# Sparse-threshold attention: plain f32 scores in two row halves of the array, P times V in two column halves, threshold on GpSimd

## The chip, the cores and the metric

One core of one Trainium2 chip runs the whole program. The metric is the device time of one execution in microseconds, lower is better. The kernel before takes 1107.55 us, the median of 3 runs (1107.27 to 1108.48).

## The reference, cut to what matters

Attention over 4 batches of 8 heads, 576 tokens, head size 64; everything is float32. Scores more than tau below the largest of their row are dropped. Two feed-forward layers (512 to 2048 to 512, 2304 tokens) follow.

```python
scores = scale * np.matmul(q, k.transpose(0, 1, 3, 2))
thresh = np.max(scores, axis=-1, keepdims=True) - tau
scores = np.where(scores >= thresh, scores, -1000000000.0)
scores = scores - np.max(scores, axis=-1, keepdims=True)
attn = np.exp(scores)
attn = attn / (np.sum(attn, axis=-1, keepdims=True) + 1e-09)
out = np.matmul(attn, v)
# x = out, heads side by side: (2304, 512)
# layer 1: h = x @ w_in;  x = (h * clip(h + 3, 0, 6) / 6) @ w_out
# layer 2: h = x @ w_in2; x = (h - tanh(h)) @ w_out2
```

## The kernel before, in words

**Stages.** The first stage is attention, about 340 us; the feed-forward layers fill the rest and are not touched. The raw instruction streams of the five engines are written by hand, in order, with semaphores between them; there is no scheduler. Each engine's stream is a function called `pair(i, par, first, last)`, which `pairs` emits for 16 pairs of heads (a loop over most of them, the first and the last written out).

**Units.** A pair has 9 units (`STEPS`): a unit is 128 query rows of one head against all 576 keys. Units 0, 2, 4, 6 are of head a, 1, 3, 5, 7 of head b, and unit 8 (`TAIL_UNIT`) holds the last 64 queries of both. In step w the TensorE (PE) stream does four things in order: the scores of unit w+2 (`score`, L671), the transposes of the masked probabilities of unit w-1 (`turn_probs`, L652 to L656), and the product with V of unit w-2 (`times_v`, L680 to L688); in step 7 also the transposes of the previous pair's output (`turn_o`, L645).

**Scores before.** ScalarE (ACT) rounds q and k to a reduced float32 type (fp32r; `q_hi` L877, `k_hi` L881) and GpSimd (POOL) forms the rest (`q_lo` L527, `k_lo` L533). The 64 rows of q's high part and the 64 of its low part are stacked to 128 rows, k stands in both row halves, and a unit takes 4 matmuls: 2 halves of the keys (288 columns each), each against k's high and k's low part. The tail unit takes 8.

**P times V before.** A plain f32 matmul per 128 keys: the stationary operand is the transposed probabilities (128 x 128), the moving one V with a column of ones (65 columns). An even unit has 4, an odd one 4 and a fifth 130 columns wide that serves both heads' last 64 keys, the tail unit 5 of 130 columns.

**The other engines.** VectorE (DVE) in step w: `take_scores` of unit w+1 (L1056, PSUM to SBUF with the row minimum), `mask` of unit w (L1071), `threshold` of unit w+1 (L1063, a 128 x 1 addition), and, after odd units and the tail, `take_o` and once `invert`. ACT in step w: the copy of the transposed probabilities of unit w-1 (L897), then `exponentiate` of unit w+1 (L871), which waits for the mask of unit w because there is one `expo` buffer, then roundings of weights or of q and k. POOL holds every large operation back until the mask of its step is done (`behind_mask`), since the two engines slow each other. SyncE (SP) issues all DMAs in order: q and k of a head each as two copies, one for each row half.

Of the kernel before, what the change touches and what calls it, by code (L numbers as in the profile page):

```python
# [5 lines left out]
ALU = mybir.AluOpType  # L6
# [10 lines left out]
X_HI_STEPS = (4, 5)  # L17
PEELED = 3
# [10 lines left out]

Q_STEP, K_STEP = {0: 2, 4: 3}, {1: 2, 5: 3}  # L30


def program(nc, batches, qT, kT, v, tau, w1_in, w1_out, w2_in, w2_out, out):
# [34 lines left out]
    with ExitStack() as whole:  # L68
# [21 lines left out]
        with ExitStack() as stage:  # L90
            def sb(name, shape, dt=F32):
# [5 lines left out]
            q_raw = (sb("q_raw", [P, SEQ])[:], x_flat[:, 0:SEQ])  # L97
            k_raw = (sb("k_raw", [P, SEQ])[:], x_flat[:, SEQ:2 * SEQ])


            A_TAIL = FULL_KEYS
            B_TAIL = A_TAIL + 2 * TAIL
            QQ = 2 * SEQ + TAIL
            spare = (slot[:, 0].rearrange("p a e c -> p (a e c)"),
                     x_ops[:, 0:T4 - 1].rearrange("p n e t -> p (n e t)"))
            kk_hi = [t[:, 0:2 * SEQ].rearrange("p (h s) -> p h s", h=2) for t in spare]
            kk_lo = [t[:, 2 * SEQ:4 * SEQ].rearrange("p (h s) -> p h s", h=2) for t in spare]
            qq = [t[:, 4 * SEQ:4 * SEQ + QQ] for t in spare]
# [39 lines left out]
        q_loaded = [sem("q_loaded_a"), sem("q_loaded_b")]  # L148
        k_loaded = [sem("k_loaded_a"), sem("k_loaded_b")]
        v_loaded = [sem("v_loaded_even"), sem("v_loaded_odd")]  # L150
        q_hi_done, q_ready = sem("q_hi_done"), sem("q_ready")
        k_hi_done, k_ready = sem("k_hi_done"), sem("k_ready")
# [202 lines left out]
        def _(sp):  # L355
# [6 lines left out]
            def load_qk(n, parity):  # L362
                if not (isinstance(n, int) and n < 2):
                    sp.wait_ge(q_ready, n - 1)
                for half in halves:
                    sp.dma_start(q_raw[parity][half], plain(qT, n, slice(0, SEQ))).then_inc(q_loaded[parity], 16)  # L366
                if not (isinstance(n, int) and n < 2):
                    sp.wait_ge(k_ready, n - 1)
                for half in halves:
                    sp.dma_start(k_raw[parity][half], plain(kT, n, slice(0, SEQ))).then_inc(k_loaded[parity], 16)  # L370
# [84 lines left out]
            load_qk(1, 1)  # L455
# [5 lines left out]
            load_qk(2, 0)  # L461
            load_qk(3, 1)

            def pair(i, par, first, last):
                if last:
                    sp.wait_ge(k_ready, HEADS)
                    load_x(0)
                    sp.wait_ge(s_ready, UNITS * (PAIRS - 1))
                    load_slot(0)
# [4 lines left out]
                if not last:  # L474
                    if not first:
# [5 lines left out]
                if not (isinstance(i, int) and i + 2 >= PAIRS):  # L481
                    load_qk(2 * i + 4, 0)
                    load_qk(2 * i + 5, 1)
# [32 lines left out]
        def _(pool):  # L516
# [5 lines left out]
            def q_lo(n, parity, ring):  # L522

                pool.wait_ge(q_hi_done, n + 1)
                at = B_TAIL if parity else 0
                low = qq[ring][HD:P, at:at + SEQ]
                pool.tensor_tensor(low, q_raw[parity][HD:P, :], low.bitcast(F32), ALU.subtract).then_inc(q_ready, 1)  # L527

            def k_lo(n, parity, ring):

                pool.wait_ge(q_ready, n + 1)
                pool.wait_ge(k_hi_done, n + 1)
                pool.tensor_tensor(kk_lo[ring][:, parity, :], k_raw[parity], kk_hi[ring][:, parity, :].bitcast(F32),  # L533
                                   ALU.subtract).then_inc(k_ready, 1)

# [15 lines left out]
            pool.wait_ge(zeroed, 1)  # L551
            pool.wait_ge(ident_ready, 2)
            q_lo(0, 0, 0)
            pool.wait_ge(q_ready, 1)
            q_lo(1, 1, 0)
# [12 lines left out]
            def pair(i, par, first, last):  # L568
                raw = par == 0
                hi, lo = slot[:, 1 + par, 0, 0:4, :], slot[:, 1 + par, 1, 0:4, :]  # L570

                def behind_mask(w):
                    pool.wait_ge(masked, UNITS * i + w + 1)

                behind_mask(0)
                if first:
                    pool.wait_ge(q_ready, 2)
                sum_pair(pool, i, raw, 2 * (i - par))
                if not last:
                    behind_mask(1)  # L580
                    pool.wait_ge(s_summed, 2 * i + 2)
                    q_lo(2 * i + 2, 0, 1 - par)
                if not first:
                    behind_mask(2)
                    if not last:
                        pool.wait_ge(q_ready, 2 * i + 3)
                    normalize(i - 1, 1 - par)
                if last:
                    for n in range(2):
                        behind_mask(3 + n)  # L590
                        split_half(i, raw, lo, hi, n)
                    for n in range(2):
                        behind_mask(5 + n)
                        split_x(n)
                    behind_mask(7)
                    split_w1_out(i, par)
                else:
                    behind_mask(3)
                    k_lo(2 * i + 2, 0, 1 - par)
                    behind_mask(4)  # L600
                    split_half(i, raw, lo, hi, 0)
                    behind_mask(5)
                    pool.wait_ge(a_lo_done, 2 * i + 1)
                    q_lo(2 * i + 3, 1, 1 - par)
                    behind_mask(6)
                    pool.wait_ge(q_ready, 2 * i + 4)
                    k_lo(2 * i + 3, 1, 1 - par)
                    behind_mask(7)
                    split_half(i, raw, lo, hi, 1)
                    behind_mask(8)  # L610
                    split_w1_out(i, par)
# [28 lines left out]
        def _(pe):  # L640
# [18 lines left out]
            def score(w, par, ring):  # L659

                if w == TAIL_UNIT:
                    parts = ((0, A_TAIL), (1, A_TAIL + TAIL))
                elif w % 2 == 0:
                    parts = ((0, w // 2 * P),)
                else:
                    parts = ((1, B_TAIL + TAIL + w // 2 * P),)
                for h in range(2):
                    keys = slice(h * HALF, (h + 1) * HALF)
                    passes = [(kk, head, at) for head, at in parts for kk in (kk_hi[ring], kk_lo[ring])]
                    for n, (kk, head, at) in enumerate(passes):  # L670
                        last = pe.matmul(scores[:, (par + w) % 2, h, 0:HALF], qq[ring][:, at:at + P],  # L671
                                         kk[:, head, keys], start=(n == 0), stop=(n == len(passes) - 1))
                last.then_inc(s_ready, 1)

            def times_v(w, side, par):
                rows = lambda j: probsT[:, side, j * P:(j + 1) * P]
                if w == TAIL_UNIT:
                    for j in range(QB):
                        values = v_nat[:, par, 0:VPLAIN].rearrange("p (a c) -> p a c", a=2)[:, :, j * OW:(j + 1) * OW]
                        last = pe.matmul(out_ps, rows(j), values, start=(j == 0), stop=(j == QB - 1))  # L680
                else:
                    head = w % 2
                    for j in range(QB - 1):
                        at = head * VPLAIN + j * OW
                        last = pe.matmul(out_ps[:, head * OW:(head + 1) * OW], rows(j), v_nat[:, par, at:at + OW],  # L685
                                         start=(j == 0 and head == 0), stop=False, skip_group_check=True)
                    if head:
                        last = pe.matmul(out_ps, rows(QB - 1), v_nat[:, par, VBOTH:VBOTH + 2 * OW],  # L688
                                         start=False, stop=True, skip_group_check=True)
# [91 lines left out]
            for head in range(2):  # L781
                pe.wait_ge(q_ready, head + 1)
                pe.wait_ge(k_ready, head + 1)
# [8 lines left out]
            def pair(i, par, first, last):  # L792
                for w in range(STEPS):
                    if not (last and w >= STEPS - LEAD):
                        if w + LEAD >= UNITS:
                            head = w + LEAD - UNITS
                            pe.wait_ge(q_ready, 2 * i + 3 + head)
                            pe.wait_ge(k_ready, 2 * i + 3 + head)
                        pe.wait_ge(s_taken, UNITS * i + w + LEAD - 1)
                        if w + LEAD < UNITS:  # L800
                            score(w + LEAD, par, par)
                        else:
                            score(w + LEAD - UNITS, 1 - par, 1 - par)
                    if w == X_STEP and not first:
# [3 lines left out]
                    if not (first and w == 0):  # L808
# [4 lines left out]
                        if t_unit == TAIL_UNIT:  # L813
                            pe.wait_ge(probsT_ready, UNITS * j + TAIL_UNIT)
# [440 lines left out]
```

## Time and profile before

| | |
|---|---|
| median of 3 runs | 1107.55 us |
| profiled execution, own time | 1107.74 us |
| its span | 1105.9 us |
| PE / DVE / ACT / POOL busy in the span | 99% / 56% / 51% / 40% |
| granted TensorE clock | 1.00 |

The span runs from the first instruction to the last; 1.8 us lie around it. Busy time of PE is modelled, so 99% says that it always had something in flight, not that it ran at its peak. The shares are averages over the attention and the feed-forward stage.

### The profile page before, as it was taken

Reading aid. Unit: us, or ns where it says so; the run is one execution under the profiler, and the core shown is the slowest. Engines: PE = TensorE matmul, PEld = TensorE weight load, DVE = VectorE, ACT = ScalarE, POOL = GpSimd, SP = SyncE. Lnnn points to the kernel's source line nnn. Section 1 sums busy time; section 2 is a strip of 40 time slices with the busy share of each in tenths; the row PEclk is TensorE's granted clock in tenths of the full one; section 3 lists DMA queues with packets and bytes.
Section 4 is the critical chain, followed back from the end, with each engine's and each line's share of the span. In section 5 each row is a group of like instructions: output and inputs, shape, how many; then the busy total and the mean of one; then the engine's idle time right before and its main releaser. Section 6 shows DMA issues by size and latency. Waiting matters only on the chain.

```text
span 1105.9 us, 21270 instructions
## 1 busy us (share of the span) xinstructions
PE 1090.4 (99%) x7584; PEld 1010.5 (91%) x7584; DVE 618.8 (56%) x1383; ACT 559.8 (51%) x1025; POOL 446.5 (40%) x390
## 2 busy tenths in 40 slices
PE   5999999999999999999999999999999999999998
PEld 5999999999999989988899888998889988998887
DVE  6899999999973434533533645743533542543311
ACT  6888888888873433533434444532432432433322
POOL 3666666665643345335244354321222212212122
PEclk9999999999999999999999999999999999999999
DMA  6555655555467686687597598774564565465261
GB/s 184 200 179 158 204 169 190 178 167 188 154 222 269 258 308 243 218 324 257 187 336 255 194 367 283 260 277 155 200 229 181 189 223 198 163 228 192 88 223 59
DMA packets 81999, 236.61 MB, mean 214 GB/s; under 512 B 7424, under 2 KB 11520, under 8 KB 79872
## 3 DMA queue, kind: packets, MB, share of 16 engines
q1 hardware_dynamic: 81920, 235.56, 60.8%
q8 instruction: 49, 0.80, 0.3%
q14 instruction: 30, 0.25, 0.1%
HBM read 187.83 MB, written 47.71 MB: 213 GB/s over the span
## 4 chain that ended last, share of the span: by engine, by line
PE 98%; DVE 0%; SPq 0%; DMA 0%; issue 0%; ACT 0%; DVEq 0%; ACTq 0%
PE h_ps L719 29%; PE y_ps L769 18%; PE y_ps L773 18%; PE turned L685 10%; PE scores L671 8%; PE turned L652 6%; PE h_ps L746 4%; PE turned L680 2%; PE turned L688 2%; PE turned L645 1%; PE turned L656 1%; DMA consts<-tau_dram 0%; SPq L370 0%; SPq L366 0%; DVE probs L1071 0%; PE turned L654 0%
## 5 line engine op out<-in xcount | busy, mean ns | idle before, releaser
L620 POOL TENSOR_TENSOR g_lo<-g,g_hi 128x512 fp32r<-128x512 f32 (+1 forms) x160 | 186.8, 1189 | 509.8 <-ACT g_hi L983 509.8
L719 PEld LDWEIGHTS h_ps<-x_ops,slot 128*128 128x128 f32 x2688 | 338.9, 191 | 11.5
L719 PE MATMUL h_ps<-x_ops,slot 128*128 128x256 f32 x2688 | 342.1, 282 | 0.0
L1071 DVE SCALAR_TENSOR_TENSOR probs<-probs,thresh,expo 128x576 f32<-128x576 f32 x144 | 147.1, 1022 | 9.0 <-ACT expo L871 1.7
L871 ACT ACTIVATE expo<-probs,neg_max 128x576 f32<-128x576 f32 x144 | 111.8, 776 | 36.0 <-DVE probs L1071 28.5
L685 PE MATMUL turned<-v_nat,probsT 128*128 128x65 f32 x1024 | 128.7, 269 | 0.0
L685 PEld LDWEIGHTS turned<-v_nat,probsT 128*128 128x128 f32 x1024 | 124.4, 192 | 0.2
L769 PE MATMUL y_ps<-g_hi,wout_hi 128*128 128x512 f32 (+1 forms) x320 | 119.3, 373 | 0.0
L769 PE MATMUL y_ps<-g_hi,wout_lo 128*128 128x512 f32 (+1 forms) x320 | 119.2, 373 | 0.0
L769 PE MATMUL y_ps<-g_lo,wout_hi 128*128 128x512 f32 (+1 forms) x320 | 118.9, 372 | 0.0
L1132 DVE TENSOR_TENSOR u<-h_ps,c 128x256 f32<-128x256 f32 x64 | 27.2, 425 | 162.5 <-PE h_ps L719 156.5
L1056 DVE TENSOR_SCALAR_CACHE_REDUCE probs<-scores,consts 128x576 f32<-128x576 f32 x144 | 116.1, 806 | 1.3 <-PE scores L671 0.8
L773 PE MATMUL y_ps<-wout_hi,g_hi 128*128 128x512 f32 x288 | 114.2, 397 | 0.0
L773 PE MATMUL y_ps<-wout_lo,g_hi 128*128 128x512 f32 x288 | 113.7, 395 | 0.0
L773 PE MATMUL y_ps<-wout_hi,g_lo 128*128 128x512 f32 x288 | 113.2, 393 | 0.0
L976 ACT ACTIVATE g<-h_ps 128x256 f32<-128x256 f32 x48 | 18.4, 383 | 181.3 <-PE h_ps L719 151.9
L897 ACT ACTIVATE probsT<-turned 128x512 f32<-128x512 f32 (+1 forms) x144 | 93.1, 647 | 17.1 <-PE turned L654 9.2
L983 ACT ACTIVATE g_hi<-g 128x512 fp32r<-128x512 f32 (+1 forms) x160 | 87.0, 582 | 23.5 <-DVE g L1138 12.8
L1132 DVE TENSOR_TENSOR cs<-h_ps,u 128x256 f32<-128x256 f32 x192 | 80.9, 422 | 31.4 <-PE h_ps L719 30.6
L974 ACT ACTIVATE g<-h_ps,consts 128x256 f32<-128x256 f32 x48 | 22.8, 476 | 147.6 <-PE h_ps L719 127.8
L1140 DVE TENSOR_TENSOR g<-h_ps,g 128x256 f32<-128x256 f32 x48 | 20.4, 425 | 120.7 <-ACT g L976 120.7
L652 PE MATMUL turned<-ident,probs 128*128 128x128 f32 x576 | 87.4, 274 | 0.5 <-DVE probs L1071 0.5
(101 smaller groups left out, 1661.9 us busy)
## 6 DMA issues: line engine op xcount, KB each, us to landing
slot<-ws SPq DMA_DIRECT2D x80, 1024.0 KB, 5.3
slot<-ws SPq DMA_DIRECT2D x64, 768.0 KB, 7.1
ws<-slot SPq DMA_DIRECT2D x16, 1024.0 KB, 4.7
ws<-prep SPq DMA_DIRECT2D x16, 1024.0 KB, 9.8
v_nat<-v_dram SPq DMA_DIRECT2D x16, 520.0 KB, 3.7
w_block<-w_in_dram SPq DMA_DIRECT2D x32, 256.0 KB, 4.9
wout_raw<-w_out_dram SPq DMA_DIRECT2D x32, 256.0 KB, 4.4
q_raw<-qT_dram SPq DMA_DIRECT2D x32, 144.0 KB, 4.1
```

The lines of the kernel that those rows point to most:

```text
L620: pool.tensor_tensor(g_lo[:, q % 2, fi, 0:width], g[:, fi, 0:width], g_hi[:, q % 2, fi, 0:width].bitcast(F32), ALU.subtract).then_inc(g_lo ...
L652: last = pe.transpose(to[:, j * P:(j + 1) * P], probs_at(w, at, at + P), ident[:])
L671: last = pe.matmul(scores[:, (par + w) % 2, h, 0:HALF], qq[ring][:, at:at + P], kk[:, head, keys], start=(n == 0), stop=(n == len(passes) ...
L685: last = pe.matmul(out_ps[:, head * OW:(head + 1) * OW], rows(j), v_nat[:, par, at:at + OW], start=(j == 0 and head == 0), stop=False, ski ...
L719: last = pe.matmul(h_ps[:, bank, 0:HALF_T], slot[:, q % 3, wp, a, kb * P:(kb + 1) * P], x_ops[:, b, xp, kb * HALF_T:(kb + 1) * HALF_T], st ...
L769: last = pe.matmul(y_ps[:, b, 0:width], w[:, f, b * P:(b + 1) * P], gg[:, q % 2, fi, 0:width], start=(first and n == 0), stop=(end and n = ...
L773: last = pe.matmul(y_ps[:, b, :], gg[:, q % 2, fi, b * P:(b + 1) * P], w[:, f, :], start=(first and n == 0), stop=(end and n == 2))
L871: act.activation(expo[:], probs_at(w, 0, SEQ), ACT.Exp, bias=neg_max[:, side:side + 1], scale=-1.0).then_inc(exp_done, 1)
L897: act.activation(probsT[:, side, 0:width], turned_of(w)[:, 0:width], ACT.Copy).then_inc(probsT_ready, 1)
L1056: dve.tensor_scalar(probs_at(w, 0, SEQ).rearrange("p (a b) -> p a b", a=2), scores[:, side, :, 0:HALF], neg_scale, None, ALU.mult, ALU.min ...
L1071: dve.scalar_tensor_tensor(p, p, thresh[:, side:side + 1], expo[:], ALU.is_le, ALU.mult).then_inc(masked, 1)
L1132: dve.tensor_tensor(out, bank(source), left, ALU.add).then_inc(summed, 1)
```

## The change

- `q_hi`, `k_hi`, `q_lo`, `k_lo`, the stacked operands and DVE's two subtractions at the start are gone. `score` reads q and k as loaded. A unit takes 2 plain f32 matmuls of 64 rows each: the first 288 keys in array rows 0 to 63, the others in rows 64 to 127. The tail unit takes 4, one for each quarter of the array.
- `times_v` splits each matmul in two by queries: 64 of them in the left column half, 64 in the right. That doubles their number.
- `threshold` moves from DVE to POOL, as a tensor addition, ahead of the step's large operation. POOL's remaining operations stand in steps 0, 2, 4, 6 and 8 (last pair: 0, 2, 3 to 7).
- q and k of a whole pair are loaded in one go of 8 DMAs at the top of the SP stream of the pair before, into buffers of their own; the wait is for the scores of the pair before that. PE waits for the DMA instead of the split.
- In step 6 PE does the transposes first and the scores of the tail unit after them.

```diff
             def score(w, par, ring):
                 for h in range(2):
-                    passes = [(kk, head, at) for head, at in parts for kk in (kk_hi[ring], kk_lo[ring])]
-                    for n, (kk, head, at) in enumerate(passes):
-                        last = pe.matmul(scores[:, (par + w) % 2, h, 0:HALF], qq[ring][:, at:at + P],
-                                         kk[:, head, keys], start=(n == 0), stop=(n == len(passes) - 1))
+                    rows, keys = slice(h * HD, (h + 1) * HD), slice(h * HALF, (h + 1) * HALF)
+                    if w == TAIL_UNIT:
+                        for head in range(2):
+                            at = 0 if head else FULL_KEYS
+                            last = pe.matmul(scores[head * TAIL:(head + 1) * TAIL, (par + w) % 2, h, 0:HALF],
+                                             q_raw[ring][head][rows, at:at + TAIL], k_raw[ring][head][rows, keys],
+                                             start=True, stop=True, tile_position=(h * HD, head * TAIL))
+                    else:
+                        head = w % 2
+                        at = w // 2 * P + (TAIL if head else 0)
+                        last = pe.matmul(scores[:, (par + w) % 2, h, 0:HALF], q_raw[ring][head][rows, at:at + P],
+                                         k_raw[ring][head][rows, keys], start=True, stop=True,
+                                         tile_position=(h * HD, 0))
             def times_v(w, side, par):
+                for turn in range(QB if w == TAIL_UNIT or w % 2 else QB - 1):
+                    for side_of in range(2):
+                        queries = slice(side_of * TAIL, (side_of + 1) * TAIL)
...
+                        last = pe.matmul(out_ps[queries, to:to + width], rows(turn)[:, queries],
+                                         v_nat[:, par, at:at + width], start=first, stop=end,
+                                         tile_position=(0, side_of * TAIL), skip_group_check=True)
             # PE, pair(): step w
+                    if w + LEAD != TAIL_UNIT:
+                        scores_ahead()
...
                         turn_probs(t_unit)
+                    if w + LEAD == TAIL_UNIT:
+                        scores_ahead()
             # POOL
+            def threshold(unit, side):
+                pool.wait_ge(s_taken, unit + 1)
+                if not (isinstance(unit, int) and unit < 2):
+                    pool.wait_ge(masked, unit - 1)
+                pool.tensor_tensor(thresh[:, side:side + 1], neg_max[:, side:side + 1], tau_abs, ALU.add
+                                   ).then_inc(thresh_ready, 1)
             # SP
+            def load_qk(j, par):
+                if not (isinstance(j, int) and j < 2):
+                    sp.wait_ge(s_ready, UNITS * (j - 1))
+                for head in range(2):
+                    for half in halves:
+                        for to, dram in ((q_raw, qT), (k_raw, kT)):
...
+                            sp.dma_start(to[par][head][half], src).then_inc(qk_loaded[par][head], 16)
```

## Rows read from the trace of the kernel before

**Rows 1.** Page, part 1: busy time by engine.

```profile
PE 1090.4 (99%) x7584; PEld 1010.5 (91%) x7584; DVE 618.8 (56%) x1383; ACT 559.8 (51%) x1025; POOL 446.5 (40%) x390
```

**Rows 2.** Windows view; busy us (instructions) by engine; second row is one head pair.

```profile
100.00:200.00 100.00, 100.00 (x849) 98.50 (x848) 93.99 (x222) 85.08 (x142) 61.90 (x51) 1.00 0.56 181
205.44:225.26 19.82, 19.82 (x170) 19.54 (x169) 18.58 (x45) 16.88 (x28) 12.20 (x10) 1.00 0.51 167
```

**Rows 3.** Chain of waits, 200 to 226 us: start us, us, what.

```profile
205.44 0.59 PE scores L671 x4
206.03 0.55 PE turned L645 x5
...
208.67 0.44 PE turned L652 x4
209.11 0.11 PE turned L656
209.22 0.84 PE turned L685 x8
...
212.04 0.28 PE turned L688 x2
212.31 0.53 PE scores L671 x4
...
213.28 1.12 PE turned L680 x10
...
216.31 0.74 PE scores L671 x4
217.05 0.59 PE turned L652 x4
...
222.82 1.05 PE scores L671 x8
...
225.26 0.58 PE scores L671 x4
```

**Rows 4.** Groups of PE by shape: busy us, mean ns, whole span.

```profile
L685 PE MATMUL turned<-v_nat,probsT 128*128 128x65 f32 x1024 | 128.7, 269 | 0.0
```

**Rows 5.** Timeline, 204 to 220 us: start us, us, engine, line, operation, idle before.

```profile
206.38 1.15 DVE L1071 SCALAR_TENSOR_TENSOR probs<-probs,thresh,expo 128x576 f32<-128x576 f32 x1
...
207.63 0.60 ACT L897 ACTIVATE probsT<-turned 128x512 f32<-128x512 f32 x1
...
208.13 0.77 ACT L871 ACTIVATE expo<-probs,neg_max 128x576 f32<-128x576 f32 x1
...
209.11 0.81 DVE L1071 SCALAR_TENSOR_TENSOR probs<-probs,thresh,expo 128x576 f32<-128x576 f32 x1
...
214.30 0.20 DVE L1063 TENSOR_SCALAR thresh<-neg_max,consts 128x1 f32<-128x1 f32 x1
...
216.12 0.81 DVE L1071 SCALAR_TENSOR_TENSOR probs<-probs,thresh,expo 128x576 f32<-128x576 f32 x1
...
217.01 1.26 POOL L540 TENSOR_TENSOR o_raw<-o_raw,inv_sum 128x640 f32<-128x640 f32 x1 [0.99 <-DVE probs L1071]
...
217.91 0.98 DVE L1071 SCALAR_TENSOR_TENSOR probs<-probs,thresh,expo 128x576 f32<-128x576 f32 x1
...
218.98 0.78 ACT L871 ACTIVATE expo<-probs,neg_max 128x576 f32<-128x576 f32 x1 [0.17 <-DVE probs L1071]
...
219.86 1.13 DVE L1071 SCALAR_TENSOR_TENSOR probs<-probs,thresh,expo 128x576 f32<-128x576 f32 x1
```

**Rows 6.** Timeline of the start, 0 to 13 us.

```profile
5.65 0.68 ACT L881 ACTIVATE slot<-k_raw 128x576 fp32r<-128x576 f32 x1 [0.69 <-DMA k_raw<-kT_dram]
...
9.69 0.14 DVE L1048 TENSOR_SCALAR consts<-consts 128x1 f32<-128x1 f32 x1
...
12.11 0.82 DVE L1056 TENSOR_SCALAR_CACHE_REDUCE probs<-scores,consts 128x576 f32<-128x576 f32 x1 [0.81 <-PE scores L671]
```

**Rows 7.** Chain of waits, 310 to 350 us: first contraction of the feed-forward.

```profile
340.38 5.66 PE y_ps L769 x48
```

More of the change, by code:

```diff
@@ L17 @@
 X_HI_STEPS = (4, 5)
+SUM_STEP, NORM_STEP = 0, 2
+LO_STEPS, OUT_LO_STEP = (4, 6), 8
+LAST_LO_STEPS, X_LO_STEPS, LAST_OUT_LO_STEP = (3, 4), (5, 6), 7
 PEELED = 3
@@ L96, in program @@
             x_flat = x_raw[:].rearrange("p k t -> p (k t)")
[L97 to L108, printed above, removed]
+            t_flat = t_sum[:].rearrange("p k t -> p (k t)")
+            q_raw, k_raw = [], []
+            for name, spare in (("q_even", x_flat), ("q_odd", t_flat)):
+                k_a, q_b, k_b = (spare[:, n * SEQ:(n + 1) * SEQ] for n in range(3))
+                q_raw.append((sb(name, [P, SEQ])[:], q_b))
+                k_raw.append((k_a, k_b))
             v_nat = sb("v_nat", [P, 2, VBOTH + 2 * OW])
@@ L360, in _ @@
             halves = (slice(0, HD), slice(HD, P))
[L362 to L370, printed above, removed]
+            def load_qk(j, par):
[4 more added lines that the diff above has]
+                        for to, dram in ((q_raw, qT), (k_raw, kT)):
+                            of_pair = dram.rearrange("(i h) d s -> h i d s", h=2)[head]
+                            src = of_pair[j] if isinstance(j, int) else                                 of_pair[bass.ds(j, 1)].rearrange("o d s -> (o d) s")
+                            sp.dma_start(to[par][head][half], src).then_inc(qk_loaded[par][head], 16)
             def load_v(i, par):
@@ L573, in behind_mask @@
                     pool.wait_ge(masked, UNITS * i + w + 1)
[L575 to L611, printed above, removed]
+                for w in range(STEPS):
+                    if not (last and w == STEPS - 1):
+                        threshold(UNITS * i + w + 1, (par + w + 1) % 2)
+                    if w == SUM_STEP:
+                        behind_mask(w)
+                        sum_pair(pool, i, raw, 2 * (i - par))
+                    if w == NORM_STEP and not first:
+                        behind_mask(w)
+                        normalize(i - 1, 1 - par)
+                    lo_steps = LAST_LO_STEPS if last else LO_STEPS
+                    if w in lo_steps:
+                        behind_mask(w)
+                        split_half(i, raw, lo, hi, lo_steps.index(w))
+                    if last and w in X_LO_STEPS:
+                        behind_mask(w)
+                        split_x(X_LO_STEPS.index(w))
+                    if w == (LAST_OUT_LO_STEP if last else OUT_LO_STEP):
+                        behind_mask(w)
+                        split_w1_out(i, par)
@@ L676, in times_v @@
                 rows = lambda j: probsT[:, side, j * P:(j + 1) * P]
[L677 to L689, printed above, removed]
+                for turn in range(QB if w == TAIL_UNIT or w % 2 else QB - 1):
+                    for side_of in range(2):
+                        queries = slice(side_of * TAIL, (side_of + 1) * TAIL)
+                        if w == TAIL_UNIT:
+                            at, width, to = (side_of * QB + turn) * OW, OW, side_of * OW
+                            first, end = turn == 0, turn == QB - 1
+                        elif turn < QB - 1:
+                            at, width, to = w % 2 * VPLAIN + turn * OW, OW, w % 2 * OW
+                            first, end = turn == 0 and w % 2 == 0, False
+                        else:
+                            at, width, to = VBOTH, 2 * OW, 0
+                            first, end = False, True
+                        last = pe.matmul(out_ps[queries, to:to + width], rows(turn)[:, queries],
+                                         v_nat[:, par, at:at + width], start=first, stop=end,
+                                         tile_position=(0, side_of * TAIL), skip_group_check=True)
                 last.then_inc(o_ready, 1)
@@ L793, in pair, with scores_ahead @@
                 for w in range(STEPS):
-                    if not (last and w >= STEPS - LEAD):
+                    def scores_ahead():
+                        if last and w >= STEPS - LEAD:
+                            return
                         if w + LEAD >= UNITS:
                             head = w + LEAD - UNITS
-                            pe.wait_ge(q_ready, 2 * i + 3 + head)
-                            pe.wait_ge(k_ready, 2 * i + 3 + head)
-                        pe.wait_ge(s_taken, UNITS * i + w + LEAD - 1)
+                            pe.wait_ge(qk_loaded[1 - par][head], 32 * (i + par) + 64)
+                        if w + LEAD != TAIL_UNIT:
+                            pe.wait_ge(s_taken, UNITS * i + w + LEAD - 1)
                         if w + LEAD < UNITS:
@@ L901, in _ @@
             act.activation(expo[:, 0:1], one_col, ACT.Exp).then_inc(table_loaded, 1)
-            for head in range(2):
-                q_hi(head, head, 0)
-                k_hi(head, head, 0)
             exponentiate(0, 0, 0)
@@ L908, in pair @@
                 for w in range(STEPS):
-                    q_head = Q_STEP.get(w) if not last else None
-                    k_head = K_STEP.get(w) if not last else None
                     if w == X_STEP and not first:
@@ L916, in pair @@
                         exponentiate(UNITS * i + w + 1, (w + 1) % UNITS, (par + w + 1) % 2)
-                    if q_head:
-                        if not first:
-                            act.wait_ge(s_ready, UNITS * i)
-                        q_hi(2 * i + q_head, q_head % 2, 1 - par)
-                    if k_head:
-                        k_hi(2 * i + k_head, k_head % 2, 1 - par)
                     if w in HI_STEPS:
@@ L1039, in _ @@
             dve.memset(o_raw[:, :, QB - 1], 1.0)
-            for ring in range(2):
-                dve.memset(qq[ring][:, A_TAIL + TAIL:B_TAIL].bitcast(mybir.dt.uint32), 0)
             dve.memset(one_col, 1.0)
@@ L1058, in take_scores @@
                                   accum_out=neg_max[:, side:side + 1]).then_inc(s_taken, 1)
-            def threshold(unit, side):
-                dve.wait_ge(s_taken, unit + 1)
-                dve.tensor_scalar(thresh[:, side:side + 1], neg_max[:, side:side + 1], tau_abs, None,
-                                  ALU.add).then_inc(thresh_ready, 1)
             def mask(unit, w, side):
@@ L1094, in invert @@
                 dve.reciprocal(inv_sum[:], inv_sum[:]).then_inc(inv_ready, 1)
-            for head in range(2):
-                dve.wait_ge(k_hi_done, head + 1)
-                dve.tensor_tensor(kk_lo[0][:, head, :], k_raw[head], kk_hi[0][:, head, :].bitcast(F32), ALU.subtract
-                                  ).then_inc(k_ready, 1)
             take_scores(0, 0, 0, True)
-            threshold(0, 0)
             def pair(i, par, first, last):
@@ L1110, in pair @@
                     mask(unit, w, side)
-                    if more:
-                        threshold(unit + 1, 1 - side)
                     if not (first and w < 2):
```

53 lines of the change are left out of this document (9 added, 44 removed).

## The prediction, on record before the result was known

> **What bounds the kernel now.** I read the page's busy times first [rows 1]: PE is in flight 99% of the span. The average hides the stages, so next the windows [rows 2]: in attention PE is busy all 100 of 100 us, but DVE is too for 93.99, ACT for 85.08. So PE sets the pace and another engine is only some per cent behind. The chain of waits says what PE's time is made of. From one pair's first scores, 205.44, to the next pair's, 225.26 [rows 3], are 19.82 us, all of it PE:
>
> - scores: 9 pieces, seven of 0.53 to 0.59, one of 0.74, the tail unit's 1.05: 5.7 us
> - transposes: 9 pieces of 4 (0.44, one 0.59), 5 single ones of 0.11, the 0.55 of the output: 5.2 us
> - P times V: 8 x 0.84 + 4 x 0.28 + 1.12 = 8.96 us.
>
> The last term is the odd one. 512 matmuls at L685 leave 1024 records [rows 4], so a plain f32 matmul is two records. Eight of them take 0.84, 0.105 us each; at L680 ten take 1.12, 0.112 each, with twice the columns (130 against 65) [rows 3]. Half the columns cost nearly the same, and so does a transpose (0.11), so what they share, the load of 128 x 128 weights, sets the time of the 65-column ones. The 130-column ones run at their streaming, 0.86 ns a column; 65 columns stream in 0.056.
>
> Attention ends where the feed-forward's contraction starts, at 340.38 [rows 7]. From there the 765 us are PE work that the change does not touch; I take them as unchanged.
>
> **The change, part by part.** *Scores.* A 288-column f32 matmul should stream two records of 288 x 0.86 = 0.248 us, 0.496. If the two row halves run wholly side by side, a unit is 0.50. If PE keeps the order of its records, the second record of the first half shares time only with the first of the second half: 3 x 0.248 = 0.74. One after the other is 0.99. The trace has no matmul in a part of the array; I take 0.6, nearest to the present 0.53 to 0.59, and 0.9 for the tail (0.50 to 1.24): 8 x 0.6 + 0.9 = 5.7, no change. Ends per pair: 4.5 and 9.9.
>
> *P times V.* If the load goes by columns, a half needs 0.053 and streams 0.056, and both sides run together, staggered by one record: 0.112 a matmul of before, 0.056 more at the end. Even units 4 x 0.112 + 0.056 = 0.50, odd ones 0.22 more for the 130-column turn, 0.73 (rounded up), tail 5 x 0.112 + 0.056 = 0.62. Pair: 4 x 0.50 + 4 x 0.73 + 0.62 = 5.54, that is 3.4 less. At the other end: the sides go one after the other, and all stays at 8.96 plus a second 130-column turn for each odd unit, 0.9: 9.9. No record pair of load and matmul in the trace is closer than 0.105; if that were a floor per record whatever its size, the doubled number would cost up to 17.9. I take 5.54.
>
> *Changes of array shape.* Each unit now goes from row halves (scores) to the whole array (transposes) to column halves (P times V): 3 a unit, 27 a pair. Nothing in the trace shows one. Below: 0. A row for a load that nothing hides is the first group of transposes after a stall, 0.59 against 0.44 [rows 3]: 0.15. If the array also empties first, up to the matmul's 0.27 from start to end [rows 4] plus that 0.15 less the normal 0.11: 0.3. I take 0.05, since a shape change need not stop the load of the part of the array that is idle: 1.35 a pair.
>
> The Trainium skill bears on that choice: its page "TensorEngine Tiling (Array Packing)", section "Tiling Modes", says that changing the tiling mode, not just the tile, drains TensorE. By it the price would be the upper one and the change a loss, the second rival below. No row of this trace can test it.
>
> PE per pair: 5.7 + 5.2 + 5.54 + 1.35 = 17.8 us, 2.0 less.
>
> *The loop between DVE and ACT.* It is the next bound. A mask ends at 218.89; the exponential starts 0.09 later, takes 0.78, and the next mask starts at 219.86: 0.97 from mask to mask, since `expo` is one buffer [rows 5]. The scores' take of 0.8 fits in that gap, so DVE's own threshold is mostly covered already: taking it away gains on DVE only where DVE is the later of the two. It was 0.20, about 0.12 net of overlap, and it is later where copies stand in the gap: the tail's step, where the threshold starts at 214.30 as a mask ends (214.37) and the next mask at 216.12, has a gap of 1.75 and gets 1.63. In step 6 ACT writes the output and the exponential comes late, 0.6 after its mask: gap 1.58 (207.53 to 209.11). So 7 x 0.97 + 1.63 + 1.58 = 10.0 us of gaps.
>
> The masks: 0.81 alone (209.11, 216.12), 0.98 when POOL's 1.26 us operation overlaps it by 0.36 (217.01 to 218.27), 1.13 to 1.15 behind POOL's longer ones [rows 5]. Before, 7 or 8 of the 9 were lengthened; now POOL has work in 5 steps: 4 x 0.81 + 4 x 0.98 + 1.13 = 8.3. Loop: 18.3. ACT has a rounding (0.68 at most [rows 6]) and a copy (0.60 [rows 5]) between two exponentials in three more steps, where a gap of 0.19 and a mask of 0.81 to 0.98 leave 1.0 to 1.2; 0.1 each, I add 0.3: 18.6 us. That is above PE's 17.8, so it decides: 19.82 - 18.6 = 1.2 a pair, 16 x 1.2 = 19.5 us.
>
> *Threshold on POOL.* POOL's large operation starts 0.1 after a mask and ends by 1.5; the following threshold is needed only when the mask two units on can start, 0.97 + 0.81 + 0.97 = 2.75 after. 1.2 us stay for a 128 x 1 addition that takes DVE 0.2. Cost 0; if it took 1.3 like POOL's large ones, 0.1 a unit would show. *ACT's and POOL's dropped splits* free engines that were not the bound; their worth is in the mask term above. *q and k loads*: the same bytes and 8 DMAs a pair, asked for a pair ahead (some 18 us), and the V and weight loads queued behind them on SP are wanted a pair later: 0, and there are at least 10 us of cover. *The tail's scores after the transposes* come 0.45 later with two units of lead: 0.
>
> *Start.* Before, k was rounded from 5.65 on, DVE split it after tau's constants (9.69), and the first take was at 12.11 [rows 6]. Now the scores are ready before tau; the take follows the constants at 9.9: 2.2 us.
>
> Sum: 1107.74 - 19.5 - 2.2 = 1086.0 us against the profiled execution's own time, which is 0.2 above the median of the runs; I say 1086.
>
> **Rivals.** *PE stays the bound, but is shorter.* Records in strict order and nothing else wrong: scores 8 x 0.74 + 1.24 = 7.2 instead of 5.7, PE 19.3: 16 x 0.5 + 2.2 = 10 less, 1097 (1090 to 1104). For it: the chain shows PE's pieces strictly one behind the other. Against: none of them had another part of the array to go to.
>
> *Each change of shape empties the array (slower).* Place: in front of the transposes, of P times V and of the scores. At 0.2, between the two upper prices: 16.45 + 27 x 0.2 = 21.9 a pair, 2.1 more: 1107.7 + 33.6 - 2.2 = 1139. It turns the sign from (19.96 - 16.45) / 27 = 0.13 us a change on (19.96 is the pair of before with the start's gain spread over it). For it: the 0.15 that a stall already exposes. Against: a load for an idle part could run ahead.
>
> *The column halves go one after the other (slower).* P times V 9.9 instead of 5.54: PE 22.2, 1107.7 + 38 - 2.2 = 1143. It is what happens if loads, which set the time of these matmuls, share one path.
>
> *POOL's threshold comes late.* Only above 1.2 us; each 0.1 beyond that is 0.1 x 144 = 14 us: about 1120.
>
> *The pieces cancel*: PE at 19.96 a pair, 1107 to 1108.
>
> **How the numbers follow.** The loop decides (1078 to 1090): 0.44, and that is the forecast. PE stays the bound (1090 to 1104): 0.22. Within 0.2% of before, which is about what a measurement of this kernel can tell from no change (2.2 us): 0.05. Array emptied: 0.17; columns one by one: 0.09; late threshold: 0.03. Faster 0.66, same 0.05, slower 0.29. The range for 8 in 10: below, PE fast and masks wholly free of POOL (9 x 0.81, 1.0 less a pair, of which ACT would let through about 0.7) gives 1074; above, it takes in the drain at the price of a stall's exposed load and a little more, 1136. The likeliest case's own range is 1074 to 1096.
>
> **What would show it.** Right: in the chain of a pair, PE no longer has all; mask, exponential, mask alternate, and PE's idle time is released by DVE's mask. Eight records of P times V span 0.5 instead of 0.84, the scores' group about 0.6. The pair is 18.6 us long. Masks split into 4 near 0.81 and 5 near 1.0 to 1.1. Thresholds on POOL land more than 1 us before their mask. First take near 9.9. Wrong: a chain that is still all PE, with gaps between the last record of one kind and the first of the next (drain), weight loads of the two column sides end to end (one path), or a pair above 19.8 us; and a feed-forward stage of another length than 765 us.

## The result: 1097.4 us, 0.9% faster, half of what was forecast

The changed kernel takes 1097.4 us, the median of 4 runs (1097.18 to 1098.33), against 1108.0 for the kernel before in the same comparison: ratio 0.9908, interval 0.9893 to 0.9923. Measured again with the last group of experiments it took 1097.92 (0.9914, 0.9898 to 0.9931). Forecast were 1086 with a range of 1074 to 1136: the sign and the range held, the size did not (10.6 us gained, 21.7 forecast, bounds 1074 to 1096 for the likeliest case alone, which it missed).

The page of the changed kernel, busy time by engine, answers to [rows 1]:

```profile
PE 1079.9 (99%) x8896; PEld 906.2 (83%) x8896; DVE 592.0 (54%) x1235; ACT 524.3 (48%) x961; POOL 442.6 (40%) x472
```

The windows cut at the first contraction of the feed-forward (columns as in [rows 2]):

```profile
0.00:329.83 329.83, 318.32 (x4074) 218.36 (x4075) 270.73 (x569) 240.20 (x393) 193.46 (x250) 1.00 0.64 190
329.83:1095.40 765.57, 761.56 (x4825) 687.81 (x4823) 321.27 (x667) 284.10 (x568) 249.12 (x223) 1.00 0.63 227
100.00:200.00 100.00, 98.64 (x1293) 67.00 (x1287) 87.69 (x179) 76.02 (x125) 60.53 (x78) 1.00 0.62 182
```

Attention ends at 329.83 instead of 340.38 [rows 7], 10.55 us earlier; the rest is 765.57 us, against 1105.9 - 340.38 = 765.52. The whole gain lies in attention. In the third row PE still has something in flight for 98.64 of 100 us, with half as many records again (1293 for 849), VectorE fell from 93.99 to 87.69 and ScalarE from 85.08 to 76.02 [rows 2].

The chain of waits, from the scores of one pair (217.42) to those of the next (236.84): start us, us, what. It answers to [rows 3].

```profile
216.15 0.65 PE scores L626 x8
216.80 0.62 PE turned L651 x16
217.42 0.69 PE scores L632 x4
218.10 0.69 PE turned L605 x5
218.80 0.44 PE turned L612 x4
219.23 0.84 PE turned L651 x20
...
222.76 0.59 PE turned L612 x4
...
225.57 0.73 PE turned L651 x20
...
228.13 0.74 DVE probs L1015
...
228.96 0.79 ACT expo L843
...
229.84 0.99 DVE probs L1015
...
231.59 0.28 ACT slot L910
...
232.11 0.56 ACT probsT L860
...
236.84 0.69 PE scores L632 x4
```

Two things are to be seen. First, what PE's pieces cost: row-half scores 0.69 (0.53 to 0.59 before), transposes 0.59 (0.44), P times V of even units 0.62 (0.84), of odd ones 0.84 (1.12), of the tail 0.73 (1.12), the tail's scores 0.65 (1.05). The transposes did not change, but cost 0.15 more. Only where one group of transposes follows another, at 218.80 after the output's, are they still 0.44. Second, the chain is PE's from 217.42 to 227.7 and then, for 7 us, goes from mask to exponential to mask, with ScalarE's rounding and copy between (231.59, 232.11). PE and the loop take turns as the bound.

Summed over a pair, PE has 8 x 0.69 + 0.65 = 6.2 of scores, 9 x 0.59 - 0.15 + 0.55 + 0.69 = 6.4 of transposes and 4 x 0.62 + 4 x 0.84 + 0.73 = 6.6 of P times V: 19.1 us. The pair is 19.4 long: 19.42 here, and 19.35 on average over the three of the starts 43.59, 62.84, 82.24 and 101.63 of the output's transposes.

### The profile page after: what moved, and what is told of

Same layout as the page of the kernel before. It is cut to its first block, busy times and chain, and to the rows that moved or that the text cites. A ratio compares the mean times of both kernels' runs of the same rounds, so it can differ in the third digit from the quotient of the medians.

```text
span 1095.4 us, 23756 instructions
## 1 busy us (share of the span) xinstructions
PE 1079.9 (99%) x8896; PEld 906.2 (83%) x8896; DVE 592.0 (54%) x1235; ACT 524.3 (48%) x961; POOL 442.6 (40%) x472
## 4 chain that ended last, share of the span: by engine, by line
PE 88%; DVE 5%; ACT 4%; issue 2%; SPq 0%; DMA 0%; DVEq 0%; ACTq 0%
PE h_ps L683 29%; PE y_ps L733 18%; PE y_ps L737 18%; PE turned L651 5%; PE scores L632 5%; PE turned L612 5%; PE h_ps L710 4%; DVE probs L1015 4%; ACT expo L843 2%; PE turned L605 1%; PE scores L626 1%; ACT probsT L860 1%; ACT slot L910 0%; DVE probs L1006 0%; PE turned L616 0%
## 5 line engine op out<-in xcount | busy, mean ns | idle before, releaser
L683 PEld LDWEIGHTS h_ps<-x_ops,slot 128*128 128x128 f32 x2688 | 339.0, 191 | 11.4
L1015 DVE SCALAR_TENSOR_TENSOR probs<-probs,thresh,expo 128x576 f32<-128x576 f32 x144 | 135.8, 943 | 18.6 <-ACT expo L843 16.9
L529 POOL TENSOR_TENSOR thresh<-neg_max,consts 128x1 f32<-128x1 f32 x144 | 87.8, 610 | 99.8 <-DVE probs L1006 99.8
L651 PE MATMUL turned<-v_nat,probsT 128*64 128x65 f32 (+1 forms) x2624 | 115.1, 232 | 0.0
L651 PEld LDWEIGHTS turned<-v_nat,probsT 128*64 128x64 f32 x2624 | 88.2, 137 | 28.5 <-issue 28.2
L612 PEld LDWEIGHTS turned<-ident,probs 128*128 128x128 f32 x576 | 61.4, 141 | 50.9 <-issue 30.4
L612 PE MATMUL turned<-ident,probs 128*128 128x128 f32 x576 | 94.0, 286 | 3.6 <-DVE probs L1015 3.0
```

Of the source, the lines that this page charges most:

```text
L529: pool.tensor_tensor(thresh[:, side:side + 1], neg_max[:, side:side + 1], tau_abs, ALU.add).then_inc(thresh_ready, 1)
L612: last = pe.transpose(to[:, j * P:(j + 1) * P], probs_at(w, at, at + P), ident[:])
L651: last = pe.matmul(out_ps[queries, to:to + width], rows(turn)[:, queries], v_nat[:, par, at:at + width], start=first, stop=end, tile_posit ...
L683: last = pe.matmul(h_ps[:, bank, 0:HALF_T], slot[:, q % 3, wp, a, kb * P:(kb + 1) * P], x_ops[:, b, xp, kb * HALF_T:(kb + 1) * HALF_T], st ...
L1015: dve.scalar_tensor_tensor(p, p, thresh[:, side:side + 1], expo[:], ALU.is_le, ALU.mult).then_inc(masked, 1)
```

## The experiments

**What one array shape costs, and a change of it.** A kernel of its own, with TensorE alone, built from the calls of `score`, `times_v` and `turn_probs`; each kind 12 times on end and then in turn:

```diff
+            for _ in range(REP):
+                s_rows()
+                turns()
+                v_cols()
```

> A kernel of its own that leaves out the attention and the feed-forward: TensorE runs groups of the sizes of this kernel, 12 of each, first one kind on end (4 transposes; 4 whole P-times-V matmuls; the same in two column halves; one column half alone; scores in two row halves; one row half alone; the tail's four quarters), then kinds in turn. Theory A (each change of array shape costs, the halves run side by side): on end, the column halves take 0.45 us a group (whole 0.42 x 2 = 0.84), one half alone also 0.45, two row halves 0.50 and one alone 0.50, quarters 0.50; in turn, each change of shape adds 0.15 to 0.19, so transposes + column halves 0.44 + 0.45 + 2 x 0.16 = 1.2, and row halves + transposes + column halves 1.39 + 0.48 = 1.87; whole matmuls and transposes in turn add nothing, 1.28. Theory B (a change is free, the halves overlap badly): column halves on end 0.6, one alone 0.45, row halves on end 0.69, one alone 0.50; in turn nothing is added to these, 0.44 + 0.69 + 0.6 = 1.73 for all three, 1.05 for transposes + column halves.

Its chain of waits (L60 transposes, L64 whole P times V, L69 column halves, L76 row halves, L83 quarters):

```profile
34.68 5.24 PE ps L60 x48
39.92 10.67 PE ps L64 x96
50.59 11.35 PE ps L69 x288
61.93 11.83 PE ps L76 x72
73.77 5.98 PE ps L83 x96
...
121.68 0.62 PE ps L69 x16
122.30 0.59 PE ps L60 x4
...
135.54 0.69 PE ps L76 x4
...
166.45 0.65 PE ps L83 x8
```

On end: transposes 5.24 / 12 = 0.44, whole P times V 10.67 / 12 = 0.89, column halves, both or one alone, 11.35 / 24 = 0.47, row halves, both or one alone, 11.83 / 24 = 0.49, quarters 5.98 / 12 = 0.50. For the column halves two windows of the same length tell both sides from one (after the times: the length, PE busy and weight loads busy, with instruction counts; those under way at an edge are counted too):

```profile
51.00:55.67 4.67, 4.67 (x168) 4.67 (x165) 0.00 (x0) 1.00 0.01 4
57.00:61.67 4.67, 4.67 (x84) 4.67 (x83) 0.00 (x0) 1.00 0.00 0
```

In 4.67 us both sides together make 165 weight loads, and one side alone makes 83, half as many. Both are ten groups (of 16 and of 8 loads), 0.47 us each. So two halves cost what one does: they run wholly side by side. In turn, each group grows by a fixed amount: transposes 0.59 (+0.15), column halves 0.62 (+0.15), row halves 0.69 (+0.20), quarters 0.65 (+0.15). For transposes, column halves and row halves it is the same behind each shape that was tried in front of them; quarters follow only column halves here. Whole matmuls and transposes in turn cost nothing extra (0.84 and 0.44). These are to the hundredth the pieces of the changed kernel's chain. Theory A holds, B (poor overlap, free change) falls.

**P times V whole again** (`times_v` of the kernel before in the changed one):

```diff
-                    for side_of in range(2):
...
+                        last = pe.matmul(out_ps[:, head * OW:(head + 1) * OW], rows(j), v_nat[:, par, at:at + OW],
```

> The changed kernel with P times V as before, whole matmuls on 128 x 128 weights. Both theories: a pair's P times V goes from 6.57 back to 8.96 us, PE 21.5 a pair, 16 x 2.1 us more than the changed kernel: about 1131. Theory A also says that no load is exposed between transposes and P times V (the chain's groups are 0.84 again, not more) while the one before the scores and the one before the transposes stay (0.69 and 0.59).

1131.41 us (1.0214, 1.0197 to 1.0231). The chain (start us, us, what) is all PE, with the old pieces of P times V:

```profile
201.06 0.59 PE turned L612 x4
...
201.75 0.84 PE turned L647 x8
202.59 0.69 PE scores L632 x4
```

Column halves are worth 34 us here, and without them the rest of the change loses 24 against the kernel before: it pays for two changes of shape a unit, 9 x (0.15 + 0.20) = 3.1 us a pair, and gets back some 1.3 on PE (scores of 4.4 instead of 5.7, worked out below). That is 1.8 a pair more by the sum; its pair is 21.5 long (the chain's starts 197.43 and 218.94), 1.7 more, and 16 x 1.7 less the earlier start of 2.6 is the 24.

**Column halves alone in the kernel before** (the diff's `times_v`, nothing else).

```diff
+                        last = pe.matmul(out_ps[queries, to:to + width], rows(turn)[:, queries],
+                                         v_nat[:, par, at:at + width], start=first, stop=end,
+                                         tile_position=(0, side_of * TAIL), skip_group_check=True)
```

> The kernel before with P times V in column halves and nothing else. Theory A: P times V 6.57 instead of 8.96, and nine times 0.15 in front of the scores, which now follow another shape: PE 18.8 a pair, so that the loop between VectorE and ScalarE (its splits of q and k and the threshold still there, 19.0 to 19.6) decides: 1095 to 1104 us. Theory B: PE 17.4, loop the same, and the scores' groups stay 0.53 to 0.58 in the chain instead of 0.68 to 0.73.

1103.17 us (0.9965, 0.9951 to 0.9979), in theory A's range. The scores grew from 0.53 to 0.73 in the chain, by the change of shape, and then the loop decides:

```profile
207.37 0.73 PE scores L671 x4
...
213.87 0.74 DVE probs L1073
214.70 0.79 ACT expo L873
...
217.61 1.07 DVE probs L1073
218.76 0.79 ACT expo L873
```

A pair is 19.7 us (output transposes at 203.50 and 223.21). So 4 of the 10 us come from this part alone. Of the other 6, some 2.3 are the earlier start (VectorE's first take is at 11.79 here, at 9.50 in the changed kernel). The rest comes with the plain scores and what goes with them; on PE they gain next to nothing once the changes of shape are paid, so it is likely the work they take off ScalarE, GpSimd and VectorE, but no run separates these.

**The threshold back on VectorE.**

```diff
-                pool.tensor_tensor(thresh[:, side:side + 1], neg_max[:, side:side + 1], tau_abs, ALU.add
+                dve.tensor_scalar(thresh[:, side:side + 1], neg_max[:, side:side + 1], tau_abs, None,
```

> The changed kernel with the threshold back on VectorE, nothing else. If the loop between mask and exponential decides in part of each pair and the 0.12 us of the threshold comes on top where copies stand in the gap: 0.1 to 0.5 a pair, 1099 to 1105 us. If PE's order alone sets the time (19.1 of 19.35 us a pair), nothing changes: 1097 to 1098.

1098.29 us (0.9917, 0.9901 to 0.9934), against 1097.4 and 1097.9 for the changed kernel: no difference that these runs can tell. In its trace the feed-forward's first contraction starts 0.9 us later (330.70 for 329.83). The moved threshold brings at most 1 us.

**The loop without PE in its way** (one turn of P times V instead of 4 or 5; the rest of that product is left out).

```diff
-                for turn in range(QB if w == TAIL_UNIT or w % 2 else QB - 1):
+                for turn in range(1):
```

> The changed kernel with only the first of the 4 or 5 turns of each P times V, so most of that product is left out (its output is not attention). PE falls to about 15 us a pair, and what remains is the loop of VectorE, ScalarE and GpSimd alone. The prediction's floor of 18.6 a pair gives 1085 us; a floor of 19.1 or more gives 1093 or more and says that the loop was under-sized too.

1088.11 us (0.9818, 0.9801 to 0.9834). A pair is 19.0 and 18.5 us (output transposes at 194.05, 213.07, 231.55), 18.75 on average: the floor of 18.6 that the prediction worked out was right to 0.15. (The granted clock is 0.98 and 0.99 between 100 and 300 us of this run, so its whole time says less than these two pairs.)

> The same with most of P times V left out, and the threshold back on VectorE: what the threshold on GpSimd is worth when PE is out of the way. As predicted (0.12 in the one step where VectorE is late): 2 us above the run with little V and the threshold on GpSimd. If VectorE's queue is late in all steps with copies (5 a pair): 5 x 0.12 x 16 = 10 us above.

That one, with the edit of the threshold's experiment besides, is inconclusive: 1099.52, but from 1089.97 to 1103.83 in 8 runs, and the granted clock of its profiled execution is not that of the others (0.98 and 0.99 in the same windows of the run before). Its windows, columns as in [rows 2]:

```profile
100.00:200.00 100.00, 89.42 (x595) 52.37 (x593) 87.93 (x216) 70.92 (x118) 31.31 (x29) 0.83 0.60 182
200.00:300.00 100.00, 88.11 (x609) 52.01 (x602) 88.98 (x220) 72.08 (x120) 32.57 (x30) 0.86 0.60 177
```

PE is busy 89 and 88 of 100 us and the granted clock is 0.83 and 0.86 of full speed on average: part of the time it was at the lower of its two levels (1.2 and 2.4 GHz). The timeline shows both in row-half scores (here 0.76 is the full-speed group, to the end of its last record):

```profile
126.69 0.76 PE L619 MATMUL scores<-x_raw,q_even 64*128 64x288 f32 x4
...
129.71 1.33 PE L619 MATMUL scores<-x_raw 64*128 64x288 f32 x4 [0.78 <-DVE probs L993]
```

The two executions with a clock near full, 0.998 and 0.997, took 1089.97 and 1090.36; the one of the run before at 0.998 took 1087.23. That is some 3 us for the threshold, nearer the 2 expected than the 10, but from three executions: what it is worth when PE is out of the way stays open.

**Two expo buffers in the changed kernel** (an exponential waits for the mask before the last one).

```diff
-            expo = sb("expo", [P, SEQ])
+            expo = sb("expo", [P, 2, SEQ])
...
-                    act.wait_ge(masked, unit)
-                act.activation(expo[:], probs_at(w, 0, SEQ), ACT.Exp, bias=neg_max[:, side:side + 1],
+                    act.wait_ge(masked, unit - 1)
+                act.activation(expo[:, side], probs_at(w, 0, SEQ), ACT.Exp, bias=neg_max[:, side:side + 1],
```

> The changed kernel in its own order with two expo buffers. If what is left between PE's 19.1 of work and the 19.35 us of a pair is the mask-exponential loop: 0.2 a pair, 1094 us. If PE's order alone decides, 1097.

> The changed kernel itself once more, on the same chip as the others of this group: 1096 to 1098.

1096.02 us (0.9893, 0.9877 to 0.9910) beside 1097.92 for the changed kernel in the same group: 1.4 to 1.9 less, a pair 19.26 (198.78, 218.03, 237.30). That lies between the two times expected, 1094 and 1097. It has the best median of the kernels that leave nothing out, though its interval and the changed kernel's overlap. With the loop opened the pair comes nearly down to PE's 19.1, so PE's work is what is left.

**Fewer changes of shape, by order.** Every second step turned round, so that like kinds meet: 18 changes a pair instead of 27. (In a step that is turned round, the scores of unit 7 also wait for one take more.)

```diff
+                    if forward:
+                        scores_ahead()
+                        turns()
+                        values()
+                    else:
+                        values()
+                        turns()
+                        scores_ahead()
```

> The changed kernel with TensorE's order turned round in every second step: scores, transposes, P times V; then P times V, transposes, scores. Two like kinds meet, so 18 changes of shape a pair instead of 27. Theory A (each change costs 0.15 to 0.19): PE's own work falls from 19.1 to 17.7 us a pair; what is left of it depends on the loop between mask and exponential: if its floor is the 18.6 of the prediction, 0.7 a pair, 1086 us; if the floor is above 19.1, nothing, 1095 to 1098. Theory B (a free change): 1097.

> The kernel of the last one with two expo buffers, so that an exponential no longer waits for the mask before it. If the loop is the bound once PE's order is turned round, this opens it: PE 17.7 and VectorE's own work (9 takes of about 0.8, masks of 0.81 to 1.1, 1.9 of copies, 17.8 a pair) decide: 1072 to 1080 us. If the loop is no bound, the same time as the last one within 2 us.

Both 1113.77 us (1.0051), 16 slower than the changed kernel. Misses on both sides. Where like kinds meet, the change of shape is indeed saved (8 score records in 1.17 instead of 2 x 0.69), but the order makes PE wait. The chain:

```profile
203.69 1.17 PE scores L633 x8
...
205.45 0.86 PE turned L652 x20
...
206.34 0.30 DVE o_raw L1040
...
206.68 0.69 PE turned L652 x16
...
219.59 0.71 ACT probsT L872
```

After an odd unit's product (205.45) the even one (206.68) may not write the shared PSUM region until VectorE has copied it out (206.34).

With the forward order in every even step of a pair that copy stands between two products only once a pair:

```diff
-                    forward = (par + w) % 2 == FORWARD
+                    forward = w % 2 == 0
```

> The turned-round order again, but with the forward order in every even step of a pair, so that the two P times V products that meet are always head a's and then head b's of the same rows, between which no output has to be copied. 19 changes of shape a pair. Theory A (the copy of the output, 0.3 us and its waits between two products that share one PSUM region, is what made the first turned-round order lose): that wait goes; PE 17.9, the loop's floor of 18.7 decides, 1087 to 1092. Theory C (late scores and the copy of the probabilities stall it just as much): 1097 to 1110.

> The same with two expo buffers. Theory A: the mask-exponential loop is open, PE 17.9 and VectorE 17.8 a pair: 1075 to 1084 us. Theory C: as the last one within 2 us.

1106.61 (0.9992, 0.9983 to 1.0002) and 1104.97 (0.9973, 0.9963 to 0.9983): in theory C's range for both. The edit did not take the copy out everywhere, though its expectation says so: unit 7, the last odd one, and the tail unit still meet, with the copy between them, as the chain shows (start us, us, what):

```profile
210.74 0.29 DVE o_raw L1039
...
211.07 0.80 PE turned L651 x20
```

So theory A was tested only in part. With the other copies out of the way 7 of the 16 us came back. The waits between 100 and 300 us (engine, line, waited for: us in total, times, longest):

```profile
DVE probs L1017 <- PE scores L632: 14.0, 24, 1.0
DVE probs L1026 <- ACT expo L854: 13.0, 41, 0.5
PEld turned L651 <- ACT probsT L871: 12.6, 33, 0.8
```

VectorE waits for late scores (14.0 us), PE for the copy of the probabilities (12.6). The same query on the changed kernel has neither row. The likely reason, by the order of the steps, is that the kind that used to stand in between and hid these was moved away. Saving a change of shape by 0.2 us does not pay for such a gap.

## Why the prediction was wrong, step by step

- *PE sets the pace, VectorE and ScalarE are close behind*: right. *Loads of 128 x 128 weights set the time of the 65-column products*: right; halving the columns nearly halved the group (0.89 to 0.47 on end). But 0.105 a record was an average with an early first one: on end it is 0.89 / 8 = 0.11, the same as for 130 columns, so whether those are set by streaming, as the prediction took it, or by the load too stays open.
- *Changes of array shape, 0.05 each, 1.35 a pair*: **the step that failed**. The traces show 0.15 in front of the transposes, 0.15 in front of column halves, 0.20 (0.15 for quarters) in front of scores: 9 x 0.15 + 9 x 0.15 + 8 x 0.20 + 0.15 = 4.45 a pair. The row that the prediction had in hand as a middle end, 0.15 for a load that nothing hides, was the right one, and the argument for going below it, that an idle part could be loaded ahead, does not hold. In the changed kernel the weight loads (PEld) are not ahead: they stand idle for 0.17 us in front of the column halves and of the row halves, and the new shape's first matmul starts within 0.01 us of its first load, as the timeline shows (start us, us, engine, line, operation, idle before):

```profile
206.10 0.67 PEld L651 LDWEIGHTS turned<-v_nat,probsT 128*64 128x64 f32 x20 [0.17 <-issue]
206.11 0.80 PE L651 MATMUL turned<-v_nat,probsT 128*64 128x65 f32 x20
...
210.95 0.30 PEld L632 LDWEIGHTS scores<-x_raw,q_even 64*128 64x128 f32 x4 [0.17 <-issue]
```

  The Trainium skill says that changing the tiling mode drains TensorE ("TensorEngine Tiling (Array Packing)", "Tiling Modes"). The traces agree in that each change costs, and that no load of the new shape runs ahead (an empty array in between they do not show directly); the price is 0.15 to 0.20 us, not the 0.3 that the prediction worked out for it.
- *Scores 0.6 (5.7 a pair), P times V 5.54*: too high by 1.3 and 0.3. The halves run wholly side by side, and four quarters' first records start within 0.02 us of each other (216.08 to 216.10), so PE does not hold one part back for another: scores 6.17 - 1.75 = 4.4, P times V 6.57 - 1.35 = 5.2 without the changes of shape. Two errors of opposite sign: 3.1 too little and 1.6 (with 0.15 of the transposes 1.75) too much, 17.8 against 19.1. So that the sign held is in part luck: with only the price of a change put right the prediction's own sum would have been 17.8 + 3.1 = 20.9 a pair, longer than the 19.82 of before, and the forecast slower.
- *The loop decides at 18.6*: the floor is 18.75, but PE at 19.1 lies above it. *The larger of two sums is the pair*: not quite. Either bound holds for some steps, and the pair is 19.4; two expo buffers gave back about 0.1 of that 0.3.
- *Threshold on GpSimd costs nothing*: right, though it was slower than thought. The timeline, VectorE's mask and GpSimd's additions:

```profile
208.64 0.81 DVE L1015 SCALAR_TENSOR_TENSOR probs<-probs,thresh,expo 128x576 f32<-128x576 f32 x1
...
208.80 0.70 POOL L529 TENSOR_TENSOR thresh<-neg_max,consts 128x1 f32<-128x1 f32 x1 [1.74 <-DVE probs L1006]
...
212.38 0.84 DVE L1015 SCALAR_TENSOR_TENSOR probs<-probs,thresh,expo 128x576 f32<-128x576 f32 x1
212.42 0.19 POOL L529 TENSOR_TENSOR thresh<-neg_max,consts 128x1 f32<-128x1 f32 x1 [0.97 <-DVE probs L1006]
```

  It takes 0.19 where no mask runs or one began at most 0.05 before it (212.42, mask from 212.38); where a mask is further under way, it ends with the mask (208.64 + 0.81 = 209.45, 208.80 + 0.70 = 209.50). Over 144 of them the mean is 0.61, and a mask waited for one once, 0.7 us at the start. *The masks get shorter*: right, 0.94 on average for 1.02, as GpSimd works beside 5 of 9.
- *Start 2.2 us*: the first take is at 9.50 instead of 12.11 [rows 6], 2.6. *Feed-forward unchanged, loads covered*: right.
- The rival "PE stays the bound, but is shorter" (1090 to 1104, 0.22) is what happened, by another cause than it named: not the order of the records, but the changes of shape. Of "each change of shape empties the array" the place was right, and 0.13 as the point where the sign turns was too low, because the other terms were smaller than taken: with those measured it is (19.96 - 4.4 - 5.05 - 5.2) / 27 = 0.2 (scores, transposes 6.4 - 1.35, P times V).

The miss of 11.4 us is 0.75 a pair, 19.35 for 18.6, times 16 = 12, less the 0.4 that the start gave beyond its 2.2.

## What to carry to other kernels

Splitting the array pays when weight loads set the time, and the halves come for the price of one; but count the changes of shape and charge each with an exposed weight load, which a trace shows wherever the engine starts after a stall. When two bounds are within some per cent of each other, neither sum need be the time (19.1 and 18.75 gave 19.4 here): look which one is later in each step. Reordering to save changes of shape must leave in place the work that hides another engine's copy.

## What was not expected of the hardware

- The price of a change depends on what follows it, not on what went before: +0.15 for 128 x 128 transposes, column halves and quarters, +0.20 for row halves and for the whole-array scores of the kernel before (0.53 to 0.73). The chain's pieces rest on modelled ends of matmuls, but the starts of single records in the kernel of array shapes agree. The first record of a new shape comes 0.09 us later than another one of the old shape would, whatever the old shape was (0.20 after transposes that are 0.11 apart, 0.15 after column halves 0.06 apart, 0.33 after row halves 0.24 apart). The second record is then late by another 0.05, by 0.10 in row halves.
- A 128 x 1 addition on GpSimd takes 0.19 us, but one that starts 0.07 us or more after VectorE's mask of 576 columns did, while that is under way, ends 0.04 to 0.05 us after the mask, whenever it began (206.36 to 207.06 beside a mask that ended at 207.02; 218.47 to 219.18, mask to 219.13); the mask itself can stay at 0.81. The large GpSimd operation that is under way when a mask starts lengthens the mask instead [rows 5].
- With most of P times V left out and the threshold on VectorE, the granted clock was 0.83 and 0.86 on average in the two windows shown, with PE in flight for 89 and 88 of 100 us. Executions of that kernel lie 14 us apart, from 1089.97 with a clock of 0.998 to 1103.83 with 0.969. Why the clock fell in this kernel and hardly in the one with the threshold on GpSimd is not shown.
